# Gathering the token tiles of a mixture-of-experts stage three tiles ahead instead of two

**Profile.** One profiled execution on the slowest core, in us unless ns is written; L12 is line 12 of the kernel. 1 busy time (PEld: TensorE's weight loads), 2 busy tenths in 40 slices (PEclk: granted clock), 3 DMA queues, 4 the chain that ended last, 5 costly groups with the idle time before them and its releaser, 6 DMA issues.

```text
span 1033.9 us, 29628 instructions
## 1 busy us (share of the span) xinstructions
PE 911.2 (88%) x11996; PEld 756.5 (73%) x11997; DVE 503.3 (49%) x905; ACT 346.0 (33%) x628; POOL 328.4 (32%) x375
## 2 busy tenths in 40 slices
PE   5998989999999999999999999266888888888874
PEld 4765667787788788878877989155777777777763
DVE  2677666657766765686574141645222222222211
ACT  1444444435444543544453221143111111121110
POOL 5355334444443334445420092302111111122101
PEclk9999989999999999999999999578999899899987
DMA  7334111111211121111101100550100000001100
GB/s 251 109 119 120 49 36 37 50 46 35 74 36 36 35 67 39 47 50 56 35 18 41 27 31 1 213 207 25 32 31 31 30 30 28 30 30 38 35 19 19
DMA packets 44666, 58.04 MB, mean 56 GB/s; under 512 B 8632, under 2 KB 37064, under 8 KB 43648
## 3 DMA queue, kind: packets, MB, share of 16 engines
q1 hardware_dynamic: 41088, 46.04, 14.5%
q0 software_dynamic: 3456, 10.24, 3.2%
HBM read 42.09 MB, written 9.84 MB: 50 GB/s over the span
## 4 chain that ended last, share of the span: by engine, by line
PE 66%; DMA 9%; issue 8%; DVE 8%; POOL 5%; ACT 2%; POOLq 2%; DVEq 0%; SPq 0%; ACTq 0%
PE banks L1482 19%; PE banks L1637 12%; PE banks L1500 10%; DMA xs<-kept_rows,index_now 8%; PE banks L1343 4%; PE banks L1410 3%; PE banks L1452 2%; PE banks L1303 2%; PE banks L1420 2%; PE banks L1432 2%; DVE ys L1270 2%; PE banks L1603 2%; PE banks L1623 1%; PE banks L1399 1%; DVE xr L981 1%
## 5 line engine op out<-in xcount | busy, mean ns | idle before, releaser
L1482 PE MATMUL banks<-xr,w12r 128*128 128x512 f32 x864 | 222.4, 404 | 0.7 <-DVE xr L981 0.7
L1482 PEld LDWEIGHTS banks<-xr,w12r 128*128 128x128 f32 x864 | 156.8, 189 | 36.3 <-DVE xr L981 1.1
L1637 PE MATMUL banks<-experts,kept 128*128 x624 | 135.9, 381 | 0.0
L1623 PE MATMUL banks<-experts,kept 128*128 x486 | 124.2, 410 | 8.5 <-DVE experts L1235 8.1
L1637 PEld LDWEIGHTS banks<-experts,kept 128*128 128x128 f32 x624 | 127.9, 219 | 2.9 <-issue 0.7
L1623 PEld LDWEIGHTS banks<-experts,kept 128*128 128x128 f32 x486 | 92.8, 196 | 29.4 <-issue 9.2
L645 POOL DMA_INDIRECT out<-ys,index_now x26 | 26.5, 1020 | 274.9 <-DVE ys L1270 274.9
L1500 PE MATMUL banks<-kept,hr 128*128 128x392 f32 x576 | 112.1, 346 | 0.0
L548 POOL TENSOR_TENSOR kb<-keys,beta_sb 128x384 f32<-128x384 f32 x24 | 29.1, 1214 | 235.8 <-PE banks L1442 235.8
L1500 PEld LDWEIGHTS banks<-kept,hr 128*128 128x128 f32 x576 | 100.7, 188 | 2.0
L914 DVE TENSOR_TENSOR picked<-inv,masks_sb 128x512 f16<-128x512 f16 x96 | 48.6, 507 | 69.0 <-ACT inv L680 67.7
(11 more groups left out here) (158 smaller groups left out, 1396.2 us busy)
## 6 DMA issues: line engine op xcount, KB each, us to landing
raw<-in_moe_w SPq DMA_DIRECT2D x6, 1536.0 KB, 7.9
kq<-in_qT SPq DMA_DIRECT2D x24, 256.0 KB, 2.7
kept_rows<-rows SPq DMA_DIRECT2D x6, 770.0 KB, 4.3
kraw<-in_k SPq DMA_DIRECT2D x24, 192.0 KB, 2.4
vals<-in_v SPq DMA_DIRECT2D x48, 96.0 KB, 2.5
w3T<-in_w3T SPq DMA_DIRECT2D x8, 512.0 KB, 4.3
w<-in_w SPq DMA_DIRECT2D x8, 384.0 KB, 3.8
xT<-yT SPq DMA_DIRECT2D x48, 64.0 KB, 2.1
```

The lines of the kernel that those rows point to most:

```text
L1482: last = mm(psum[:, UP + w, :], w12r[:, p, w, k, j * P:(j + 1) * P], xr[:, r, k, :], start=(k == 0 and p == r), stop=(k == KT - 1 and p == 1))
L1623: last = mm(psum[:, f, :], xsr[:, w, p, k, :], experts[:, bass.ds(slot * (2 * WE) + at, FF // 2)], start=(k == 0 and p == r), stop=(k == K ...
L1637: last = mm(psum[:, 4 + w, 0:DM], hTr[:, p, k, :], experts[:, bass.ds(slot * (2 * WE) + at, DM)], start=(k == 0 and p == r), stop=(k == FT ...
```

**Starting point.**

| | before |
|---|---|
| three runs | 1034.01, 1036.3, 1040.86 us |
| the profiled execution | 1035.74 us, its span 1033.9 us |
| PE (matmul) busy | 911.2 us, 88% |
| PEld (weight load) busy | 756.5 us, 73% |
| DVE busy | 503.3 us, 49% |
| ACT busy | 346.0 us, 33% |
| POOL busy | 328.4 us, 32% |
| third stage, from the first gather to the last store's issue | 662.0 to 1026.8 us |

**Reference program.**

```
logits = x @ w_gate + modality_bias[modality_id]
e_idx = np.argmax(logits, axis=1)
gate_w = probs[np.arange(N), e_idx]
for e in range(E):
    mask = e_idx == e
    if not mask.any():
        continue
    h = np.maximum(x[mask] @ w1[e], 0.0)
    out[mask] = gate_w[mask, None] * (h @ w2[e])
```

**Change tried.** A constant AHEAD = 3 takes the place of the number 2. The gathers of tiles 0, 1 and 2 stand ahead of the loop, and tile n of GpSimd's program gathers tile n + 3. The buffer that this uses is (r + 3) mod 4, the one of tile n - 1, so the wait ahead of the gather is now for the store of tile n - 1, the one issued just before it. `table` gets one entry more. The number of buffers, the other engines' programs, and the order of gather and store within a tile stay.

```
-TABLE = TILES + 2
+AHEAD = 3
+TABLE = TILES + AHEAD
...
-            gather(0, 0)
-            gather(1, 1)
+            for n in range(AHEAD):
+                gather(n, n)
 
             def tile(i, r):
                 n = i * TURN + r
-                ahead = (r + 2) % TURN
-                since(pool, stored[ahead], 16 * (i + (r + 2) // TURN))
-                gather(n + 2, ahead)
+                ahead = (r + AHEAD) % TURN
+                since(pool, stored[ahead], 16 * (i + (r + AHEAD) // TURN))
+                gather(n + AHEAD, ahead)
```

**Predicted.** TensorE's third-stage waits for late gathers, which also lower its clock, were taken as the bound. 57.4 + 16.0 + 4.8 - 0.1 = 78.1 us, less 1 to 2 for joints, gave 77: 959 us, range 953 to 978.

**Effect.** The kernel now needs 8.5% less time.

The changed kernel takes 947.62 us, the median of four runs (947.43 to 949.15), against 1035.15 us of the kernel before (four runs, 1032.87 to 1040.86): a ratio of 0.915, 95% interval 0.911 to 0.919, or 87.5 us less. I had forecast 959 us, 77 us less, with a range of 953 to 978. The profiled execution has a span of 947.3 us against 1033.9, 86.6 us less.

A forecast was written before the change was run, and what follows sets the result against it.

The forecast's parts named there:

- What bounds the kernel, and the gather's move: Third stage: TensorE waits for late gathers; issued for tile n + 3, they land with 4.9 us to spare.
- Term 1: Third stage: all TensorE waits for gathers, 57.4 us in 25 tiles, are removed.
- terms 2 and 3: Third stage, low clock removed: 16.0 us in 24 matmuls of tiles 3 to 25; 4.8 in tiles 1, 2 and row transposes.
- The second way: Third stage from 696.87: 25 tiles of 9.91 us end at 944.6, against 1024.19 for the last `ys`: 79 us gained.
- joints between groups of four: Third stage: 1 to 2 us taken off the gain for joints between groups of four tiles.
- Terms 4 and 5: Fourth early gather during expert loads, taken as 0, bounded by 7.4 us; one more table entry, 0.1 us.
- What is late next: TensorE itself; closest is VectorE's last weight split at tiles 1 and 2, from 706.6, up to 2 us if late.
- The rule against the change: Every gather now waits behind a store's HBM write receipt, called surprisingly long; by the fit the store takes 2.5 us.
- The low clock did not stay: Rival, third stage: gaps are not all of the low clock's cause, only the waits go; 979 us, chance 0.10.
- No smaller wait took its place: Rival, TensorE's issue or VectorE and ScalarE: 0.3 to 0.8 us in each of 25 tiles; 967 to 979 us, chance 0.12.
- The gather did not stay late: Rival, GpSimd's queue: the new wait eats the tile gained, TensorE waits as before; 1036 us, chance 0.02.
- The slow one: Rival: GpSimd's queue becomes the loop from a store landing of 9.2 us; 1057 us at 10, chance 0.02.

The follow-up runs named there:

- experiment 1: Changed kernel with the gather of tile n + 3 behind, not ahead of, the store of tile n in GpSimd's queue: 1029.47 us, ratio 0.990.
- run with five multiplications: Changed kernel with five idle GpSimd multiplications between the wait for the landed store and the gather in each tile: 958.40 us.
- experiment 2: Kernel before, gathers still late, with TensorE filling the time ahead of the row transposes with identity transposes: 1016.25 us, ratio 0.977.
- experiment 4: Changed kernel with row transposes in one tile of four also waiting for the gather one tile further on: 985.77 us, ratio 0.949.
- experiment 7: Changed kernel with eight idle GpSimd multiplications between the wait for the landed store and the gather in each tile: 1022.12 us.
- experiment 3: Changed kernel with the gather behind the tile's own store in one tile of four: 967.06 us, ratio 0.931.
- the two multiplications: Changed kernel with two idle GpSimd multiplications between the wait for the landed store and the gather in each tile: 952.19 us.

**Why the prediction was right, and where it was wrong.**

- **What bounds the kernel, and the gather's move: right.** The wait is gone in every tile, the chain of the stage is TensorE's alone, and experiment 1 takes the gain back with the same number of tiles ahead. Forecast of the path for a gather: its transposes could start 10.0 us after `ys` and are due after 14.9, so 4.9 to spare. In the tile whose `ys` starts at 745.32 it is issued at 751.29 and lands some 3.2 us later, 9.2 us after `ys`; its transposes start at 759.80, 14.5 after `ys`, so 5.3 are to spare. The run with five multiplications bears it out, since 4.45 us more brought no stop from tile 3 to the last but one.
- **Term 1, waits for gathers, 57.4 us: mis-sized, and the step that failed.** It measured 61.5 us. I took the profile's idle time for the cost of a stop, but the listed duration of the group ahead ends 0.17 us later than the next group could have started: 25 x 0.17 = 4.2 us. The section on the profile before says that starts are firmer than ends, and I then added up ends.
- **The row transposes in terms 2 and 3: mis-sized.** I counted only the four tiles at the low clock, 1.4 us. From start to start they cost 5.6 us more before than after, as every one behind a late semaphore was slower.
- **The second way, 25 tiles of 9.91 us: wrong in the same place.** 9.91 us was the busy time of a tile with a stop, so it held the tail and the slow restart. A tile without one is 9.61 us: 0.79 + 4.26 + 0.25 + 4.31. That the two ways agreed (78 and 79 us) was no check, since both rested on the same ends. The time at which the gather is needed has the same error in it, 14.9 us after `ys` for 14.5.
- **The 1 to 2 us for joints between groups of four: wrong.** There are none to see; the tiles take 9.60 to 9.63 us, at the joints too. Together 4.1 + 4.2 + 1.1 us make 9.4 of the 9.9 us between my 77 and the 86.87 us of the table. The rest is 0.4 us in the 24 matmuls and 0.1 elsewhere. The range's lower end allowed for a tile shorter by 0.2 us. It was 0.3, so the tile of 9.91 us, which holds the first two of these, is what put the time below the range.
- **The clock, terms 2 and 3: right.** 16.0 + 3.4 us for the 24 matmuls against 19.8 measured, and 19 us between the spans in experiment 2. The Trainium skill, TensorE: Matmul & The Clock Gate, section "HAM oscillation — how this bites in real kernels", has waits for a DMA bring the low rate back, and work that outlasts them keep the high one. The traces agree: 1.00 over 240 us in the changed kernel, and 5.5 to 6.7 us for the 24 matmuls behind each of the six stops of experiment 4. That the low rate is the default, which the prediction draws from this section, stands in the Trainium skill, TensorE: Matmul & The Clock Gate, section "What's actually happening".
- **Terms 4 and 5, nothing and 0.1 us: right within what is seen.** TensorE's first tile of the sum starts at 697.07 against 696.87. In the other profiles of kernels with the change it starts between 694.65 and 697.28, so these terms are too small to be told from that. The fourth early gather landed in 7.5 to 7.7 us like its neighbour, and nothing waited for it.
- **What is late next: right.** VectorE's last split starts at 706.43, forecast 706.6, and TensorE did not wait for it.
- **The rule against the change.** The stores landed in 2.2 to 3.5 us, up to 0.9 more than before, and GpSimd's wait for them was 56.1 us in all. It cost nothing here, since it and the rest of GpSimd's loop leave 3.9 us of a tile. The Trainium skill, DMA: Bandwidth & Descriptors, section "Anatomy of one DMA — SWDGE (gpsimd) path", warns of the write receipt in such a wait. No run here shows how much of the wait that is.
- **The rivals.** The low clock did not stay. No smaller wait took its place. The gather did not stay late. The slow one did not come with 4.45 us more work for GpSimd in each tile, and came with 7.16 (experiment 7).

**What to carry to other kernels.**

Count a prefetch's distance in us from issue to need, along the queue it stands in, and not in tiles; then check what the queue now waits for against the period of the engine that sets the pace. Price a stop from start to start, against a place in the trace where the same group is followed at once: here the 24 matmuls of every tile were one (listed with 4.49 us, and 4.33 from 737.17 to the next start at 741.50), and tile 0 was one for the row transposes (0.25 us to the 24 matmuls); they would have shown the difference. A sum done two ways from the same rows is one sum.

**What the runs showed of the hardware that I had not expected.**

- **In these runs short stops lowered the clock only sometimes, long ones always.** Of the five short stops in experiment 3 (1.6 to 1.8 us) one was followed by 24 matmuls of 6.02 us, and it was the shortest; before, 8 of 21 such tiles were; of the six stops over 3.9 us in experiment 4 all were. Experiment 7 fills the gaps: none of its eight stops of 0.6 to 0.9 us was, and 9 of its 12 of 2.1 to 2.5 us were. The runs' spread goes with it, though no run tests the link alone: the kernel before ranges over 1030.17 to 1045.14 us in 11 runs beside changed kernels that stay within 946.77 to 949.05, and experiment 2, with the waits but no idle stretch, stays within 1.1 us beside runs of the kernel before that cover 9.1.
- **GpSimd is slower beside VectorE's weight splits.** The copy of 128x2 values that takes 0.18 us took 3.31 us beside the split at 705.08, and the two multiplications just ahead of it 2.82 us instead of 1.72; with five, the first five took 6.68 instead of 4.45 there. That the splits are the cause is read from the coincidence alone. The Trainium skill, DMA: Bandwidth & Descriptors, section "SWDGE vs HWDGE vs iDMA", says that VectorE can lock GpSimd out of SBUF in one of its modes. No run here shows whether these splits run in it.
